# One-hot rows of the slot tables laid out by pairs of tiles instead of by eight

**Profile.** The page is one execution under the profiler, slowest core; times in us unless marked ns, Lnnn a source line. Parts: engine busy times, 40 slices in busy tenths (PEclk is TensorE's granted clock), DMA queues, the critical chain, the costliest instruction groups (busy, mean ns, idle before and its releaser), DMA issues.

```text
span 1353.9 us, 30681 instructions
## 1 busy us (share of the span) xinstructions
PE 1324.5 (98%) x10645; PEld 1266.2 (94%) x10645; DVE 974.0 (72%) x1471; ACT 825.6 (61%) x1390; POOL 427.3 (32%) x459
## 2 busy tenths in 40 slices
PE   7999989999999999999999999999999999999996
PEld 6995449999999999999999999899999999999996
DVE  5877337777777777789877789777777777777773
ACT  5775246666666666666656666556666666666662
POOL 5663012111111111123222243224444444444432
PEclk9998699999999999999999999999999999999998
DMA  7999528666677666679767667447666666666650
GB/s 272 334 319 307 2 91 293 215 227 213 221 230 231 213 226 214 220 235 164 235 212 221 232 194 229 157 156 233 221 214 222 229 222 203 222 226 224 219 179 1
DMA packets 205671, 287.00 MB, mean 212 GB/s; under 512 B 41270, under 2 KB 167876, under 8 KB 205604
## 3 DMA queue, kind: packets, MB, share of 16 engines
q1 hardware_dynamic: 192068, 250.90, 59.8%
q0 software_dynamic: 13536, 35.21, 7.8%
HBM read 252.59 MB, written 35.44 MB: 213 GB/s over the span
## 4 chain that ended last, share of the span: by engine, by line
PE 93%; DVE 3%; ACT 1%; POOL 1%; issue 1%; DMA 0%; DVEq 0%; SPq 0%; ACTq 0%; POOLq 0%
PE bank L1522 39%; PE bank L1502 39%; PE bank L1426 4%; PE bank L1486 3%; PE bank L1402 2%; PE bank L1388 1%; PE bank L1367 1%; PE bank L1348 1%; PE bank L1361 1%; DVE hT L453 1%; DVE gx L443 1%; POOL fg L994 1%; DMA w1raw<-in_moe_w 0%; ACT th L1186 0%; ACT sq L1200 0%
## 5 line engine op out<-in xcount | busy, mean ns | idle before, releaser
L1502 PE MATMUL bank<-xs,w1h 128*128 128x256 f32 x3008 | 558.4, 283 | 3.0 <-DVE hl L743 1.5
L1502 PEld LDWEIGHTS bank<-xs,w1h 128*128 128x128 f32 x3008 | 460.7, 188 | 4.6 <-DVE hl L743 1.7
L1269 ACT ACTIVATE hh<-bank 128x512 fp32r<-128x512 f32 x376 | 224.6, 597 | 388.7 <-PE bank L1502 388.7
L1522 PE MATMUL bank<-w2h,hl 128*128 128x264 f32 (+1 forms) x1504 | 424.9, 282 | 0.0
L1522 PE MATMUL bank<-w2h,hh 128*128 128x264 f32 (+1 forms) x1504 | 424.9, 282 | 0.0
L1522 PE MATMUL bank<-w2l,hh 128*128 128x264 f32 (+1 forms) x1504 | 424.6, 282 | 0.0
L1502 PE MATMUL bank<-xs,w1l 128*128 128x256 f32 x1504 | 419.9, 279 | 0.0
L743 DVE SCALAR_TENSOR_TENSOR hl<-bank,hh 128x512 fp32r<-128x512 f32 x376 | 259.9, 691 | 189.0 <-ACT hh L1269 185.1
L1522 PEld LDWEIGHTS bank<-w2l,hh 128*128 128x128 f32 x1504 | 283.3, 188 | 0.0
L1522 PEld LDWEIGHTS bank<-w2h,hh 128*128 128x128 f32 x1504 | 283.2, 188 | 0.0
L1522 PEld LDWEIGHTS bank<-w2h,hl 128*128 128x128 f32 x1504 | 282.9, 188 | 0.0
(11 more groups left out here) (172 smaller groups left out, 960.4 us busy)
## 6 DMA issues: line engine op xcount, KB each, us to landing
w1raw<-in_moe_w SPq DMA_DIRECT2D x94, 1024.0 KB
w2raw<-in_moe_w SPq DMA_DIRECT2D x94, 1024.0 KB, 5.6
rows_b<-yb SPq DMA_DIRECT2D x94, 128.0 KB, 2.2
xin<-in_x SPq DMA_DIRECT2D x19, 512.0 KB, 5.2
fin<-in_f_logit SPq DMA_DIRECT2D x19, 512.0 KB, 7.0
rows_a<-h_rows SPq DMA_DIRECT2D x19, 512.0 KB, 5.3
w_stage<-in_moe_w SPq DMA_DIRECT2D x12, 512.0 KB, 7.9
xb<-rows_a,row_i POOLq DMA_INDIRECT x94, 4.9
```

The costliest lines, as they stand in the source:

```text
L1269: nc.scalar.activation(hh[:, j, :], bank[j % UB][:, :], ACT.Relu).then_inc(hid_hi, 1)
L1502: ins = mm(bank[j % UB][:, f * GW:(f + 1) * GW], w[p][:, o:o + P], xs[:, p, a, c * GW:(c + 1) * GW], start=k == 0, stop=k == 3 * DC - 1)
L1522: ins = mm(bank[Y_BANK + rows_slot(i, t)][:, 0:n], a[:, j, f * GW + t * P:f * GW + (t + 1) * P], w[p][:, 2 * j + f, 0:n], start=(j, f, k) ...
```

**Starting point.**

- median of three runs: 1358.53 us
- the profiled execution, its time and its span: 1355.69 us, 1353.9 us
- TensorE matmul busy: 1324.5 us, 98%
- VectorE busy: 974.0 us, 72%
- ScalarE busy: 825.6 us, 61%
- GpSimd busy: 427.3 us, 32%
- table matmuls (L1426) in the chain that ended last: 4% of the span

**Computes.**

```python
h = f[:, t] * h + i[:, t] * x[:, t]          # f, i from f_logit and lower_bound, 5056 steps
# layer 1: logits = normalised(h) @ normalised(expert_emb).T / tau;  layer 2: logits = y @ w_gate
expert_idx = np.argmax(logits, axis=1)
probs = softmax(logits); gate_w = probs[np.arange(N), expert_idx]
for e in range(E):
    mask = expert_idx == e
    out[mask] = gate_w[mask, None] * (np.maximum(x[mask] @ w1[e], 0.0) @ w2[e])
```

**Modification.** In `lane_oh`, `tile_oh` and `vals` the eight tiles of a chunk were the innermost dimension; now they are four pairs outside, with only the two tiles of a pair innermost. So consecutive columns of one tile lie 4 bytes apart where they lay 16. The comparison tables `lane_rep` and `tile_rep` shrink to match, and a column of -1 pads the odd last tile. In the first sort, the experts of the pairs are found before the low halves of the first weights are made and no longer after; ScalarE makes the high halves between the chunks and no longer at the end; and a unit of gate work stands after every second chunk (five in all) and no longer after every third (three).

```diff
-        lane_oh = sb("lane_oh", [P, RS, P, RC], bf16, sr)
-        tile_oh = sb("tile_oh", [P, RS, ST, RC], bf16, sr)
-        vals = sb("vals", [P, RS, 2 * ST, RC], bf16, sr)
+        RH = RC // 2
+        lane_oh = sb("lane_oh", [P, RS, RH, P, 2], bf16, sr)
+        tile_oh = sb("tile_oh", [P, RS, RH, ST, 2], bf16, sr)
+        vals = sb("vals", [P, RS, RH, 2 * ST, 2], bf16, sr)
...
-        lane_rep = sb("lane_rep", [P, P, RC], bf16, sr)
-        tile_rep = sb("tile_rep", [P, ST, RC], bf16, sr)
+        lane_rep = sb("lane_rep", [P, P, 2], bf16, sr)
+        tile_rep = sb("tile_rep", [P, ST, 2], bf16, sr)
...
                 mark["slots"] = count[0]
+                link(v.tensor_scalar(empty[:, :], v1, 0.0, None, ALU.is_equal))
+                mark["table read"] = count[0]
+
+                find_experts(0, NP)
+                mark["experts"] = count[0]
                 for c in range(DC):
                     split_w1_lo(Index(0), c)
                 for half in range(2):
                     split_w2_lo(Index(0), half)
-                link(v.tensor_scalar(empty[:, :], v1, 0.0, None, ALU.is_equal))
-                mark["table read"] = count[0]
-
-                find_experts(0, NP)
-                mark["experts"] = count[0]
...
-                v.tensor_tensor(tile_oh[:, g % RS, 0:W, 0:w], tile_rep[:, 0:W, 0:w],
-                                where[:, 0, t0:t0 + w].unsqueeze(1).to_broadcast([P, W, w]),
-                                ALU.is_equal).then_inc(oh_ok, 1)
...
+                h = -(-w // 2)
+
+                def of_two(ap2, n):
+
+                    return ap2.rearrange("p (h r) -> p h r", r=2).unsqueeze(2).to_broadcast([P, h, n, 2])
+
+                v.tensor_tensor(tile_oh[:, g % RS, 0:h, 0:W, :],
+                                tile_rep[:, 0:W, :].unsqueeze(1).to_broadcast([P, h, W, 2]),
+                                of_two(where[:, 0, t0:t0 + 2 * h], W), ALU.is_equal).then_inc(oh_ok, 1)
...
                 for q, t0 in enumerate(range(0, TT, RC)):
                     scaled(q, min(RC, TT - t0), ST)
-                    if q % 3 == 2:
+                    if q % 2 == 1:
                         keep_turned(u)
+                        if u == E + 2:
+                            keep_sums(0)
                         u += 1
+                    elif q > 0:
+                        n = q // 2 - 1
+                        (split_w1_hi if n < 2 else split_w2_hi)(Index(0), n % 2)
...
                 for t in range(w):
-                    ins = mm(table, lane_oh[:, g % RS, :, t], vals[:, g % RS, 0:2 * W, t],
+                    ins = mm(table, lane_oh[:, g % RS, t // 2, :, t % 2],
+                             vals[:, g % RS, t // 2, 0:2 * W, t % 2],
                              start=first and t == 0, stop=last and t == w - 1)
...
                     chunk(q, min(RC, T - t0), ST, bank[TAB_BANK][:, 0:2 * ST], q == 0, t0 + RC >= T)
-                    if q % 3 == 2:
+                    if q % 2 == 1:
                         gate_step(u)
```

More of the change, by code:

```diff
@@ L537, in routing @@
                 link(v.tensor_copy(where[:, :, 0:T], ints[:, 1:3, 0:T]))
-                dve.wait_ge(rep_ok, 2)
+                dve.wait_ge(rep_ok, 3)
                 for q, t0 in enumerate(range(0, T, RC)):
@@ L573, in one_hots @@
                 wait(dve, valp_ok, g + 1 - RS)
-                v.tensor_tensor(tile_oh[:, g % RS, 0:W, 0:w], tile_rep[:, 0:W, 0:w],
-                                where[:, 0, t0:t0 + w].unsqueeze(1).to_broadcast([P, W, w]),
-                                ALU.is_equal).then_inc(oh_ok, 1)
-                v.tensor_tensor(lane_oh[:, g % RS, :, 0:w], lane_rep[:, :, 0:w],
-                                where[:, 1, t0:t0 + w].unsqueeze(1).to_broadcast([P, P, w]),
-                                ALU.is_equal).then_inc(lane_ok, 1)
+                h = -(-w // 2)
[4 more added lines that the diff above has]
+                                of_two(where[:, 0, t0:t0 + 2 * h], W), ALU.is_equal).then_inc(oh_ok, 1)
+                v.tensor_tensor(lane_oh[:, g % RS, 0:h, :, :],
+                                lane_rep[:, :, :].unsqueeze(1).to_broadcast([P, h, P, 2]),
+                                of_two(where[:, 1, t0:t0 + 2 * h], P), ALU.is_equal).then_inc(lane_ok, 1)
                 dve.wait_ge(oh_ok, g + 1)
-                v.tensor_tensor(vals[:, g % RS, 0:W, 0:w], tile_oh[:, g % RS, 0:W, 0:w],
-                                tileno[:, t0:t0 + w].unsqueeze(1).to_broadcast([P, W, w]),
-                                ALU.mult).then_inc(valt_ok, 1)
+                v.tensor_tensor(vals[:, g % RS, 0:h, 0:W, :], tile_oh[:, g % RS, 0:h, 0:W, :],
+                                of_two(tileno[:, t0:t0 + 2 * h], W), ALU.mult).then_inc(valt_ok, 1)
             def find_experts(p0, pairs):
@@ L1015, in number_tables @@
                 for table, count_t in ((lane_rep, P), (tile_rep, ST)):
-                    pool.iota(table[:, :, :], pattern=[[1, count_t], [0, RC]], base=0,
+                    pool.iota(table[:, :, :], pattern=[[1, count_t], [0, 2]], base=0,
                               channel_multiplier=0,
                               allow_small_or_imprecise_dtypes=True).then_inc(rep_ok, 1)
+                pool.memset(where[:, :, TT:TT + 1], -1.0).then_inc(rep_ok, 1)
             def shift_logits():
@@ L1215, in scaled @@
                 wait(act, tab_ok, g + 1 - RS)
-                nc.scalar.activation(vals[:, g % RS, W:2 * W, 0:w], tile_oh[:, g % RS, 0:W, 0:w],
+                h = -(-w // 2)
+                nc.scalar.activation(vals[:, g % RS, 0:h, W:2 * W, :], tile_oh[:, g % RS, 0:h, 0:W, :],
                                      ACT.Copy, scale=part1[:, 0:1]).then_inc(valp_ok, 1)
@@ L1230, in routing @@
                     scaled(q, min(RC, TT - t0), ST)
-                    if q % 3 == 2:
+                    if q % 2 == 1:
                         keep_turned(u)
+                        if u == E + 2:
+                            keep_sums(0)
                         u += 1
+                    elif q > 0:
+                        n = q // 2 - 1
+                        (split_w1_hi if n < 2 else split_w2_hi)(Index(0), n % 2)
+                assert u == E + 4
                 for u in range(u, WUNITS):
                     keep_turned(u)
[L1236 to L1240, removed]
                 keep_sums(1)
```

**Estimate beforehand.** TensorE, busy 98% of the time, was taken as the limit where the change acts. Savings of 19, 3, 3, 12 and 1 to 2 us, together 38 us, gave 1320 us, with a range of 1311 to 1338 us.

**Effect.** The edit saved 2.8% of the run time.

The changed kernel takes 1319.36 us (median of four runs, 1318.09 to 1321.17), the one before took 1358.01 us beside it. The ratio is 0.9717, with a 95% interval of 0.9705 to 0.9729: 38.7 us less.

What follows compares the result with a forecast made beforehand.

Steps and rivals of the forecast that it cites:

- Cost by the step of the columns: Table matmuls: 1.8 ns a column put down to the 16-byte step; at 4 bytes about 0.1 us each expected.
- First table, 19 us: First table, all on the chain: 79 matmuls fall from 27.2 to about 8 us, so 19 us go.
- The units of gate work between the chunks, 3 us: Units between first-table chunks take 4.4 us there, 2.9 us later; denser TensorE work should give back some 3 us.
- The wait for the first weights, 3 us: Between gate units and first layer: the wait shrinks by 3 us, experts being known some 20 us before the units end.
- Middle table, 1 to 2 us: Middle table, with 64 columns: its matmuls give 1 to 2 us.
- Last table, 12 us: Last table: 94 matmuls fall from 0.23 to 0.1 us each, giving 12 us.
- VectorE in the first table: If shorter inner runs halve VectorE's rate, a chunk takes 3 us and the first table gives back about 8 us.
- the likeliest case: VectorE makes lane_oh in 0.69 us and a chunk in about 1.6 us, less than half TensorE's time for two chunks and a unit.

**Why the prediction was right.**

The prediction was 1320 us with a range of 1311 to 1338; the time was 1319.4. Its reason was the right one too. The layout change alone, with the old order of the first sort, gave 1317.8 us from 1358.1, and the order alone gave 1358.4: the whole gain comes from the table matmuls' columns lying 4 bytes apart and not 16. Point by point:

- **Cost by the step of the columns.** It was read from two rows: 1.8 ns a column for two sizes of table, where ordinary matmuls of 4-byte values took 0.5. The same cost for each column at two sizes pointed to how the columns are read, and putting one operand back at a time showed that it is the moving operand's step. With only the moving operand back at 16 bytes, a matmul took 0.34 us again; with only the weights back, 0.11. With 8 bytes for both it took 0.18, with 4 bytes 0.097, the 0.1 us that was forecast, and with 2 bytes 0.10. The low clock wasn't the cause: 24 of them took the same 8.3 us at a granted clock of 0.85 and of 0.67.
- **First table, 19 us.** 79 x (0.344 - 0.097) = 19.5 us.
- **The units of gate work between the chunks, 3 us.** The term was under-sized: three units took 14.4 us between slow chunks and take 3 x 2.9 = 8.6 at full clock, so 5.8 us came back. The granted clock was 0.60 from 150 to 170 us and is 1.00 now. The prediction had the first unit's 4.4 us, by which three units give back 4.5 us and not 3; the later two took 4.9 and 5.1.
- **The wait for the first weights, 3 us.** This term was wrong: it gave about 0.2 us. In the kernel before, TensorE stood still for these weights for 1.5 us, so 3 us were never there to be had. Now the experts are found before the low halves and the second pair's weights land in time, but in the profiled run TensorE's clock was at 0.66 of full speed in the first 5 us of the layer, and its first 24 up matmuls took 4.63 us where 2.83 is usual. From the first up to the first 24 down matmuls it was 7.9 us, and 8.1 with the layout alone, which still had the wait. In another run with the experts early, whose clock stayed at 1.00 there, it was 6.8 us, so 1.3 us is the most that the runs show for this term. With experts early or late, and ScalarE's high halves behind the table in both, the ratios to the kernel before were 0.9693 and 0.9681, within each other's intervals.
- **Middle table, 1 to 2 us.** Under-sized: the 64 matmuls of 64 columns took 7.94 us in the chain and take 2.09 now, 5.85 us less, from 0.124 to 0.033 us each. The prediction gave every table about 0.1 us a matmul, whatever its columns.
- **Last table, 12 us.** 94 x (0.230 - 0.076) = 14.5 us, of which 4 were given back: TensorE waits 3.9 us in all for VectorE's rows (the one-hot rows and their products), eight times, where it waited for none before. The prediction looked for this only in the first table. With TensorE's chunks one step later there, nothing else changed, the kernel took 1312.5 us, and the waits were gone.
- **VectorE in the first table.** It kept its rate with runs of two (0.54 us for 752 elements), as the likeliest case had it. What was not seen is ScalarE: the high halves of the weights, made between the chunks, delay its rows, and TensorE sat idle for 3.5 of the 30 us from 130 to 160 us. With those halves put behind the table again it was 0.8 us, and the kernel took 1315.3 us.

So the sum of 38 us was right by terms that were wrong in both directions: 2.8 and about 4 us too small for the units and the middle table, 2.8 too large for the weights' wait, 3.5 and 4 us of new waits that were not in it, and 2.5 us too small for the last table before those waits. That the total agreed to 1 us was luck; the range of 27 us had room for it.

The new order of the first sort brought nothing measurable (1317.8 without it, 1319.4 with it, ratios 0.9709 and 0.9717 with intervals that overlap). Of its parts, the high halves between the chunks probably cost some 3 us (0.9717 with them, 0.9693 without, intervals that just touch).

**What to carry to other kernels.**

When the time of a matmul for each column is far above that of its neighbours, and the same for two sizes, look at the distance between the columns of its moving operand in memory, and count bytes passed, not elements: 16 bytes cost 1.83 ns a column here, 8 bytes 0.97, 4 bytes 0.52, and 2 bytes gave nothing more. Bring columns together only as far as the engine that writes them stays in its fast mode; here that was two 2-byte values side by side. And when a stage gets much shorter on one engine, look in every place where it meets the others: a step of slack for the consumer (some 5 us here) was worth more than a reordering that gave its gain back to another engine and the clock.

**What the runs showed that was not expected.**

- A table 16 bytes longer, and nothing else, cost 7 to 9 us of 1319: the tiles behind it moved, and 12 up matmuls took 1.43 to 1.44 us and not 1.41 to 1.42. Which tile's address does it was not tried. An experiment that changes the size of a tile must put it behind those that the fast loops read; two of the runs here had to be read with this taken off.
- Beside matmuls that read slowly the granted clock was low although TensorE counts as busy throughout: 0.60 over 20 us. It was 0.66 to 0.83 in the ten-microsecond stretches from 130 to 180 us of both other kernels with 16 bytes in the moving operand, and 1.00 from 130 to 160 us in all with 8 bytes or less but one: with 2 bytes it was 0.83 from 140 to 150 us, where TensorE, waiting for VectorE's rows, was busy for 6.8 of the 10 us. So the step cost more than its own matmuls show, here 5.8 us in the units between them.
- The clock also took back most of what a removed wait had saved, at the start of the first layer (0.66 from 175 to 180 us, 24 matmuls where the kernel with the wait made 30), but not in every kernel that had removed it: in one it stayed at 1.00. Why stays open.
